# Attention followed by two MLPs: projections behind the transposes in the first unit, and a new order of ScalarE's and VectorE's work in two MLP steps

## What was changed

In the first unit of the first pair the projections of head 1 are issued behind the two transposes instead of ahead of them. The third head (head 2) is rounded on ScalarE in the first pair after unit 2 instead of after unit 1. In the MLP's second step (step 1) ScalarE rounds the combined weights between the two tiles' relu and exponential instead of ahead of both; VectorE scales the last columns of x after its first gate instead of ahead of it; and the first combination of x for the next chunk moves from the end of step 1 into step 2, between the sums and the gate.

```diff
@@ TensorE, unit
                     scores(u + AHEAD, (k + AHEAD) % UNITS, operands(place, (k + AHEAD) // TILES))
+                transpose_probs(i, u, k, 0)
+                transpose_probs(i, u, k, 1)
                 if first and k == 0:
                     signs(head, operands(place, later))
-                transpose_probs(i, u, k, 0)
-                transpose_probs(i, u, k, 1)
@@ ScalarE, unit
                 split_hi(i, u, k, 0)
                 split_hi(i, u, k, 1)
-                if first and k == 1:
+                if first and k == 2:
                     round_qk(2, 0, 2, 1)
@@ ScalarE, MLP steps
                 if step + 1 < 2 * LAYER:
                     if step:
                         round_w(step + 1)
-                    round_sums(step + 1)
+                    if step != 1:
+                        round_sums(step + 1)
                 if weights_out_at(step):
                     round_wo(*weights_out_at(step))
                 for f in range(2):
+                    if step == 1 and f == 1:
+
+                        round_sums(step + 1)
                     act.wait_ge(added, SUMS * step + (C21 if f else C12))
@@ VectorE
-            def finish_x():
+            def finish_x(part):
 
                 i = PAIRS - 1
-
-                dve.wait_ge(x_scaled, 2 * i)
-                dve.wait_ge(second_moved[1], 16 * PAIRS)
-                tt(x_sum[1][:], x_parts[1][:, 0, :], x_parts[1][:, 1, :], ALU.add).then_inc(last_summed, 1)
-                dve.wait_ge(last_summed, 1)
-                dve.wait_ge(last_inv_in, 16)
-                rows, inv, dst = ...
-                tt(dst, rows, inv, ALU.mult).then_inc(last_scaled, 1)
+                if part == 0:
+
+                    dve.wait_ge(x_scaled, 2 * i)
+                    dve.wait_ge(second_moved[1], 16 * PAIRS)
+                    tt(x_sum[1][:], x_parts[1][:, 0, :], x_parts[1][:, 1, :], ALU.add).then_inc(last_summed, 1)
+                else:
+                    dve.wait_ge(last_summed, 1)
+                    dve.wait_ge(last_inv_in, 16)
+                    rows, inv, dst = ...
+                    tt(dst, rows, inv, ALU.mult).then_inc(last_scaled, 1)
@@ VectorE, MLP steps
                     combine_w(2, (S2, S4))
-                    finish_x()
+                    finish_x(0)
                 else:
                     sums(step, (U2, U4, U3, C22, C11, C12, C21))
+                if step == 2:
+                    combine_x(1, T1)
                 gate(step, 0)
+                if step == 1:
+                    finish_x(1)
@@
                 if 0 < step < 2 * LAYER - 2:
                     combine_w(step + 2)
+
                 first = 0 if q else 1
-                if q + 1 < 2 * CHUNKS and first <= p < first + 4:
+                if q + 1 < 2 * CHUNKS and first <= p < first + 4 and step != 1:
                     combine_x(q + 1, (T1, T3, T2, T4)[p - first])
```

More of the change, by code:

```diff
@@ L1311, in combine_w @@
                     last.then_inc(w_combined, 1)
-            def finish_x():
+            def finish_x(part):
                 i = PAIRS - 1
-                dve.wait_ge(x_scaled, 2 * i)
-                dve.wait_ge(second_moved[1], 16 * PAIRS)
-                tt(x_sum[1][:], x_parts[1][:, 0, :], x_parts[1][:, 1, :], ALU.add).then_inc(last_summed, 1)
-                dve.wait_ge(last_summed, 1)
-                dve.wait_ge(last_inv_in, 16)
-                rows, inv, dst = [ap.rearrange(order, t=HT) for ap, order in
-                                  ((x_sum[1][:], "p (t c) -> p t c"), (last_inv, "p (c t) -> p t c"),
-                                   (x32[:, x_cols(i, 1)], "p (t c) -> p t c"))]
-                tt(dst, rows, inv, ALU.mult).then_inc(last_scaled, 1)
+                if part == 0:
[5 more added lines that the diff above has]
+                    dve.wait_ge(last_inv_in, 16)
+                    rows, inv, dst = [ap.rearrange(order, t=HT) for ap, order in
+                                      ((x_sum[1][:], "p (t c) -> p t c"), (last_inv, "p (c t) -> p t c"),
+                                       (x32[:, x_cols(i, 1)], "p (t c) -> p t c"))]
+                    tt(dst, rows, inv, ALU.mult).then_inc(last_scaled, 1)
             def combine_x(q, n):
```

## The program it belongs to

```python
def _attn_ref(q, k, v, proj):                       # q, k, v: (2, 8, 768, 64), proj: (64, 6)
    q_bits = (np.einsum('bhsd,dk->bhsk', q, proj) > 0)
    k_bits = (np.einsum('bhsd,dk->bhsk', k, proj) > 0)
    ...
    mask = q_bucket[:, :, :, None] == k_bucket[:, :, None, :]
    scores = np.where(mask, scale * np.matmul(q, k.transpose(0, 1, 3, 2)), -1e9)
    ...
    return np.matmul(softmax(scores), v)

def _moe_ref(x, w_in, w_out):                       # x: (1536, 512), w_in: (512, 2048), w_out: (2048, 512)
    h = x @ w_in
    return np.where(h > 0, h, np.exp(np.minimum(h, 0)) - 1) @ w_out

def _moe2_ref(x, w_in, w_out, s, b):
    r = np.maximum(x @ w_in, 0)
    return (s * (r * r) + b) @ w_out
```

## Where the time went without the edit

| | |
|---|---|
| median of three runs | 738.39 us |
| profiled execution | 738.77 us, span 736.9 us |
| granted TensorE clock, mean | 0.999 |
| TensorE busy | 728.1 us (99%) |
| VectorE busy | 556.4 us (75%) |
| ScalarE busy | 501.6 us (68%) |
| GpSimd busy | 496.5 us (67%) |
| TensorE's share of the chain that ended last | 79% |

### Profiler output for the unedited kernel

How to read it: one execution, slowest core, us unless ns; L and a number is a source line. 1 busy time by engine, 2 the same in 40 slices (tenths; PEclk the granted TensorE clock), 3 DMA queues, 4 the chain that set the end, 5 groups by cost and what they waited for, 6 DMA issues and landing times.

```text
span 736.9 us, 14171 instructions
## 1 busy us (share of the span) xinstructions
PE 728.1 (99%) x4617; PEld 666.1 (90%) x4617; DVE 556.4 (75%) x1185; ACT 501.6 (68%) x941; POOL 496.5 (67%) x436
## 2 busy tenths in 40 slices
PE   8999999999999999999999999999999999999998
PEld 5999999999999889988998899989998999899986
DVE  6888888888888887877666777677767776766764
ACT  7888888888885767575657666577566656474552
POOL 6678899999998687835654577677655454644340
PEclk9999999999999999999999999999999999999999
DMA  5686765665524222321112223132112211131101
GB/s 167 160 177 134 162 169 138 156 170 123 136 61 107 86 89 85 115 58 58 31 56 59 61 88 110 58 95 85 52 57 78 78 47 58 58 102 43 58 1 57
DMA packets 78287, 67.82 MB, mean 92 GB/s; under 512 B 9284, under 2 KB 66964, under 8 KB 78228
## 3 DMA queue, kind: packets, MB, share of 16 engines
q1 hardware_dynamic: 77940, 66.80, 33.6%
q10 hardware_dynamic: 288, 0.26, 0.1%
HBM read 46.23 MB, written 3.19 MB: 67 GB/s over the span
## 4 chain that ended last, share of the span: by engine, by line
PE 79%; POOL 9%; DMA 4%; issue 4%; ACT 2%; DVE 2%; SPq 0%; POOLq 0%; DVEq 0%; ACTq 0%
PE acc L939 35%; PE h_ps L919 32%; PE pt_ps L859 4%; PE pv_ps L874 2%; PE pv_ps L875 2%; PE s_ps L845 2%; PE s_ps L846 2%; POOL pt_lo L562 2%; DMA x_parts<-x_second 2%; POOL qqk L550 1%; POOL pt_hi L560 1%; DMA qqk<-qqk 1%; POOL x L578 1%; POOL x_sum L569 1%; DMA qqk<-bits 1%
## 5 line engine op out<-in xcount | busy, mean ns | idle before, releaser
L624 POOL TENSOR_TENSOR wi_lo<-w_raw,wi_hi 128x512 fp32r<-128x512 f32 x96 | 98.8, 1030 | 188.6 <-ACT wi_hi L1035 186.0
L919 PE MATMUL h_ps<-xb_hi,wi_hi 128*128 128x256 f32 x672 | 190.2, 283 | 0.5 <-DVE u_sb L1362 0.5
L919 PE MATMUL h_ps<-xb_hi,wi_lo 128*128 128x256 f32 x672 | 190.2, 283 | 0.0
L919 PE MATMUL h_ps<-xb_lo,wi_hi 128*128 128x256 f32 x672 | 190.2, 283 | 0.0
L919 PEld LDWEIGHTS h_ps<-xb_hi,wi_hi 128*128 128x128 f32 x672 | 128.8, 192 | 2.6 <-DVE u_sb L1362 0.7
L919 PEld LDWEIGHTS h_ps<-xb_lo,wi_hi 128*128 128x128 f32 x672 | 128.8, 192 | 1.8
L919 PEld LDWEIGHTS h_ps<-xb_hi,wi_lo 128*128 128x128 f32 x672 | 128.8, 192 | 0.0
L629 POOL TENSOR_TENSOR wi_lo<-wi_sum,wi_hi 128x512 fp32r<-128x512 f32 x96 | 122.6, 1298 | 1.9 <-ACT wi_hi L1035 1.9
L1157 ACT ACTIVATE r_sb<-h_sb 128x512 f32<-128x512 f32 x96 | 60.0, 625 | 76.8 <-DVE h_sb L1379 76.8
L1217 DVE TENSOR_SCALAR_CACHE_REDUCE probs<-s_ps 128x768 f32<-128x768 f32 x96 | 91.8, 957 | 10.4 <-PE s_ps L846 7.6
L939 PE MATMUL acc<-g_hi,wo_late 128*128 128x512 f32 x288 | 91.8, 390 | 0.0
(11 more groups left out here) (122 smaller groups left out, 1676.1 us busy)
## 6 DMA issues: line engine op xcount, KB each, us to landing
w_raw<-w_in_dram SPq DMA_DIRECT2D x96, 256.0 KB, 3.1
wo_raw<-w_out_dram SPq DMA_DIRECT2D x32, 256.0 KB, 2.9
raw<-qk_dram SPq DMA_DIRECT2D x15, 384.0 KB, 5.8
qqk<-kt SPq DMA_DIRECT2D x15, 384.0 KB, 4.6
raw_v<-v_dram SPq DMA_DIRECT2D x16, 192.0 KB, 4.9
x_parts<-x_second SPq DMA_DIRECT2D x16, 192.0 KB, 6.5
qqk<-qqk SPq DMA_DIRECT2D x15, 192.0 KB, 2.8
kt<-kt SPq DMA_DIRECT2D x15, 192.0 KB, 4.6
```

The costliest lines, as they stand in the source:

```text
L624: return nc.gpsimd.tensor_tensor(flat(lo[:, j]), w_raw[step % 2][:, cols], flat(hi[:, j]).bitcast(F32), ALU.subtract)
L919: last = mm(h_ps[bank][:, 0:Q], w[i][:, k * P:(k + 1) * P], x[j][:, k * Q:(k + 1) * Q], start=k == 0 and m == 0, stop=k == DK - 1 and m == 2)
```

## A guess before measuring

The prediction took TensorE as the limit, busy 728.1 of 736.9 us. Gains of 0.5 us in the first attention units and 0.6 us in the MLP's third step sum to -1.1 us: 737.3 us, range 736.4 to 738.4 us.

## Timing with the edit

Change in run time: -0.21%.

With the change the kernel takes 735.87 us, the median of 22 runs, against 737.80 us for 22 runs of the kernel before, which include the three of the table above. The ratio is 0.9979, with a 95% interval of 0.9971 to 0.9987: faster, by 1.0 to 2.1 us. The profiled execution took 737.24 us with a span of 735.4 us, 1.5 us less than the 736.9 us before.

What follows compares the result with a forecast made beforehand.

Steps and rivals of the forecast that it cites:

- the starting point: Whole kernel: the old time of 738.4 us, from which the forecast gain of 1.1 us was taken to reach 737.3 us.
- the rule that no more than the idle gaps in TensorE's rows can come back: Two places where matmuls wait: TensorE is the limit, so the change can return at most the gaps there.
- the MLP term: MLP's third step: TensorE's 0.54 us wait for u_sb should vanish; -0.6 us with the restart of the matmuls.
- The attention term: First attention units: transposes 0.7 to 1.1 us earlier, of which only about 0.5 us reaches the steady units; -0.5 us.
- moves behind the next copy: First attention units, ScalarE: its 0.86 us rounding leaves its place ahead of the exponential and copy that lead to the transposes.
- The reason given for the MLP term: MLP's third step: combination of x goes behind the sums, and the first relu ahead of the rounding shifts VectorE's chain forward.
- The way to the other side: Attention: later projections delay copies of bits and keys, two waits of 1.1 us, 739.5 us; slower by over 0.2%: chance 0.07.

## Afterwards

### Why the prediction was wrong in the time and partly in the reasons

The forecast was 737.3 us, within 736.4 to 738.4 us; the kernel takes 735.87 us. Two steps failed: the starting point, and the rule that no more than the idle gaps in TensorE's rows can come back, by which the MLP term was sized. The main cause of the outcome is two stops of TensorE, one that the change removes and one that it shortens. In the MLP's third step the hidden product waited for VectorE's sums, and the distance between two output products falls from 11.43 to 10.50 us (0.93 us). In the first attention units the transposes waited for low parts (1.5 us in sum, 0.9 us after the change), and from the ninth unit on TensorE is 0.63 us earlier (28.70 to 28.07 us) and is still 0.61 us earlier when the MLP's output products begin. With the attention half alone the kernel took 736.58 us against 737.64 us (ratio 0.9983, 0.9974 to 0.9992), with the MLP half alone 736.50 us (0.9984, 0.9975 to 0.9993), and their traces show 0.62 and 0.93 us, which add up to what the whole change gives in its trace. The medians only allow this: their gains, 1.06 and 1.14 us, sum to 2.2 us, more than the 1.93 us of the whole.

- **The starting point, the step that missed most.** The forecast was 738.39 us, the median of three runs, less 1.1 us. Twenty-two runs of the same kernel have a median of 737.80 us: 0.59 us of the miss of 1.4 us. Executions of either kernel differ by more than the change is worth (737.31 to 741.65 us before, 735.37 to 739.62 us after), and two sources are visible. The traces of the kernel before and after both hold 1.0 us of waits for copies of the bits, and both take 209.8 us from the ninth unit to the first output product; the traces of six kernels that differ from these only in parts of the change have no such wait and take 208.2 to 208.4 us. The traced execution of the changed kernel (737.24 us) and three others (737.15 to 737.25 us) lie 1.5 us above the group of nine at 735.65 to 735.77 us. And in the trace of one kernel that leaves the attention units as they were TensorE's granted clock was 0.50 from 19 to 21 us, 1.00 in all others, and the ninth unit came 1.75 us later. The base for so small a change should have been given the spread of such executions, and the range with it; taken from 737.80 us, the same 1.1 us would have given 736.7 us. Of the rest, 0.1 and 0.3 us are the two terms below; the last 0.4 us (1.93 us between the medians, 1.54 us in the traces) lie within the interval of the ratio, which allows 1.0 to 2.1 us, and no trace explains them; their cause is open.
- **The attention term, 0.5 us forecast, 0.6 us measured.** The order of events came as forecast: the transposes in the idle time ahead of the projections, the transposes of the third and fourth units 0.63 and 0.94 us earlier, part of it lost again. The forecast took both moves as one and said that the rounding "moves behind the next copy". The first projections' wait of 0.43 us for GpSimd is gone, as forecast. What it did not see is that the load of the third head's rows lands at about 15.0 us. With only the projections moved, ScalarE reached the rounding early, waited 0.58 us for this load, and the ninth unit's transposes came at 28.76 us, no gain. With only the rounding moved they came at 28.75 us, no gain either. Both are needed. The reading is that the first gives ScalarE a lead and the second keeps it from being spent on waiting for a load; the rounding with its load there in time was not run. The Trainium skill, "PSUM — Partial Sum Buffer", section "Engine vs sequencer instructions", says that ScalarE's queue is strictly first in, first out; the trace agrees, as the exponential behind the rounding started only at 15.79 us, although ScalarE had stood still for 0.58 us; with both moves the same exponential ran at 14.32 us.
- **The MLP term, 0.6 us forecast, 0.93 us measured: mis-sized.** The forecast held that no more than TensorE's gaps can come back. The term was read off a row that showed TensorE idle for 0.54 us, plus a little for the restart. That idle time counts from the modelled end of the last matmul. By starts, the matmul ahead of the stop began at 247.44 us and the late one at 248.25 us, 0.81 us apart where the stream runs at 0.12 us: 0.69 us lost. The restarted matmul's successor came after 0.22 us, another 0.10 us, and the same happened on a smaller scale at 249.11 us (0.04 and 0.10 us), with no wait named. The sum is 0.93 us, just what the change gave back.
- **The reason given for the MLP term was half wrong.** The forecast treated the move of the combination and the earlier relu as two helps for the same wait, the second shifting VectorE's whole chain forward. With the combination moved alone, 0.22 us of the 0.93 us came. With the relu ahead of the rounding and the combination left in place, the stretch grew by 0.34 us: GpSimd's split then started 0.24 us ahead of the combination, and the combination took 1.79 us instead of 0.68 us. Only both together clear the path, since the earlier relu would otherwise push the combination into GpSimd's work. The forecast also let the combination fit into VectorE's idle time at its new place: there it took 1.22 us instead of 0.68 us, again behind a split of GpSimd, but TensorE did not wait for it.
- **The way to the other side did not come.** The forecast feared that later projections would delay the copies of bits and keys and priced this at two waits of 1.1 us, a figure that no row gives (the two waits for bits in the trace before are 1.0 us in sum). VectorE wrote the first bits 0.3 us later (12.22 to 12.52 us), but the key copy was issued at 12.63 us in both kernels and the bits copy at 13.68 us before and 13.62 us after, and TensorE's wait for bits is 1.0 us in both traces. GpSimd's split of head 2 came 0.8 us later (16.23 to 17.06 us) without holding up a matmul.

### What to carry to other kernels

Moves on engines that each work in order do not add up: before a piece of work is put earlier or its forerunner is taken away, look up when its input lands and what the neighbour engine does at the new time, and test the moves in pairs, as each of the four parts here was worth 0, 0, 0.22 and -0.34 us alone and 0.61 and 0.93 us in pairs. Size a stop of TensorE by the distance between the starts of its matmuls against that of the running stream, and look for a second, smaller one just behind it. For a change of 0.2%, the median of three runs is no base: traces with and without one kind of wait differed by 1.5 us, almost as much as the change is worth.

### What the runs showed of the hardware

In these traces, of two elementwise instructions of VectorE and GpSimd that each read two tensors of SBUF, the one that starts later waits for the other. With VectorE first by 0.02 us, its 128x512 combination took 0.68 us and GpSimd's 128x512 split 1.81 us, against a mean of 1.32 us for the splits of this size in the kernel before. With GpSimd first by 0.24 us, VectorE's combination took 1.79 us and ended 0.54 us after GpSimd's split had ended (248.05 us). At its new place, in the changed kernel, the combination started at 248.93 us while a split was running, took 1.22 us, and again ended 0.54 us after the end of that split (249.61 us); so it did with the MLP half alone. This is what the Trainium skill, "SBUF — State Buffer", section "Who interferes with whom", states: a VectorE instruction with both inputs in SBUF contends with GpSimd's reads, and the order of issue decides who blocks; the traces here agree. The split that went first took 1.49 us beside the combination and 1.48 us in the changed kernel, where no combination ran beside it, so the combination cost it nothing.

A stop of TensorE cost more than its length: in the kernel before, the successor of a late matmul came 0.22 us after it instead of 0.12 us, twice within 1 us.

TensorE's granted clock could fall for a few us in one execution and not in another of the same attention units: 0.50 from 19 to 21 us, with score matmuls of 0.52 instead of 0.34 us, and the ninth unit 1.75 us late. TensorE had stood idle for 1.04 us before; with 1.45 us of idle time at the same place in another run the clock stayed at 1.00.
